# The last product of a fused attention and MLP kernel by Strassen's seven block products

**Profile.** One profiled execution on the slowest core, in us unless ns is written; L12 is line 12 of the kernel. 1 busy time (PEld: TensorE's weight loads), 2 busy tenths in 40 slices (PEclk: granted clock), 3 DMA queues, 4 the chain that ended last, 5 costly groups with the idle time before them and its releaser, 6 DMA issues.

```text
span 505.3 us, 8603 instructions
## 1 busy us (share of the span) xinstructions
PE 497.5 (98%) x3424; PEld 463.5 (92%) x3424; DVE 281.6 (56%) x632; ACT 218.7 (43%) x429; POOL 53.2 (11%) x69
## 2 busy tenths in 40 slices
PE   8889999999999999999999999999999999999997
PEld 7669999999999999999999999999889889989987
DVE  5765754555445245577766685786644643552501
ACT  6575532442334155263442624565644632551410
POOL 6585310201000000500000000000000000000000
PEclk9999999999999999999999999999999999999999
DMA  8999534112022021152312221122010010001001
GB/s 273 304 263 268 141 110 157 43 43 84 2 83 84 1 85 40 44 163 88 126 42 84 84 84 43 42 84 83 1 43 22 0 43 21 1 21 43 0 1 62
DMA packets 13127, 40.53 MB, mean 80 GB/s; under 512 B 1728, under 2 KB 2240, under 8 KB 13088
## 3 DMA queue, kind: packets, MB, share of 16 engines
q1 hardware_dynamic: 12656, 39.20, 24.9%
q10 hardware_dynamic: 432, 0.79, 0.4%
HBM read 36.84 MB, written 3.15 MB: 79 GB/s over the span
## 4 chain that ended last, share of the span: by engine, by line
PE 89%; DMA 5%; POOL 2%; DVE 1%; issue 1%; ACT 1%; SPq 0%; POOLq 0%; ACTq 0%; DVEq 0%
PE ps L977 78%; PE ps L1221 9%; DMA V<-in_V 3%; DMA wraw<-in_w 2%; PE ps L1032 1%; DMA vT<-in_vT 1%; PE ps L980 1%; POOL Vs L408 1%; POOL vwin L424 1%; DVE m2a_lo L828 0%; ACT m2a_hi L577 0%; POOL u_lo L432 0%; DVE s_sum L870 0%; ACT w_hi L577 0%; DVE yT L814 0%
## 5 line engine op out<-in xcount | busy, mean ns | idle before, releaser
L977 PE MATMUL ps<-h_hi,w_hi 128*128 128x384 f32 x256 | 87.2, 341 | 0.7 <-DVE yT L814 0.7
L977 PE MATMUL ps<-h_hi,w_lo 128*128 128x384 f32 x256 | 85.8, 335 | 0.0
L977 PE MATMUL ps<-h_lo,w_hi 128*128 128x384 f32 x256 | 85.8, 335 | 0.0
L977 PE MATMUL ps<-u_hi,w_hi 128*128 128x384 f32 x160 | 55.3, 345 | 0.0
L977 PE MATMUL ps<-u_hi,w_lo 128*128 128x384 f32 x160 | 53.7, 336 | 0.0
L977 PE MATMUL ps<-u_lo,w_hi 128*128 128x384 f32 x160 | 53.7, 336 | 0.0
L977 PEld LDWEIGHTS ps<-h_hi,w_hi 128*128 128x128 f32 x256 | 48.0, 188 | 2.5 <-issue 1.5
L977 PEld LDWEIGHTS ps<-h_lo,w_hi 128*128 128x128 f32 x256 | 48.1, 188 | 0.0
L977 PEld LDWEIGHTS ps<-h_hi,w_lo 128*128 128x128 f32 x256 | 48.0, 188 | 0.0
L560 ACT ACTIVATE h_hi<-ps 128x384 fp32r<-128x384 f32 x40 | 19.7, 492 | 62.7 <-PE ps L977 62.6
L809 DVE SCALAR_TENSOR_TENSOR h_lo<-ps,h_hi 128x384 fp32r<-128x384 f32 x40 | 22.3, 557 | 40.2 <-ACT h_hi L560 40.0
(11 more groups left out here) (140 smaller groups left out, 990.2 us busy)
## 6 DMA issues: line engine op xcount, KB each, us to landing
wraw<-in_w SPq DMA_DIRECT2D x42, 512.0 KB, 3.5
vwin<-in_vw SPq DMA_DIRECT2D x7, 580.5 KB, 12.1
kT<-in_kT SPq DMA_DIRECT2D x8, 400.0 KB, 8.8
vT<-in_vT SPq DMA_DIRECT2D x8, 384.0 KB, 10.1
out<-scratch SPq DMA_DIRECT2D x11, 256.0 KB, 2.0
qt<-in_qT SPq DMA_DIRECT2D x6, 384.0 KB, 11.4
vwin<-in_vw SPq DMA_DIRECT2D x1, 387.0 KB, 10.2
qt<-in_qT ACTq DMA_DIRECT2D x1, 384.0 KB, 7.8
```

The source lines that it names most:

```text
L977: return nc.tensor.matmul(o, lhsT, rhs, start=start, stop=stop)
```

**Timings so far.**

| what | before |
|---|---|
| time, median of 3 | 506.3 us |
| the profiled execution: time, span | 507.36 us, 505.3 us |
| TensorE matmul busy | 497.5 us (98%) |
| VectorE, ScalarE, GpSimd busy | 281.6, 218.7, 53.2 us |
| window 402 to 505.3 us: VectorE, ScalarE, GpSimd busy | 38.9, 34.1, 0 us |
| VectorE in the last stage: square (384), remainder (384), gating (512), (256) | 558, 559, 690, 425 ns |
| ScalarE in the last stage: ReLU (384), rounding (384), mixing (384), sigmoid (512) | 491, 525, 618, 593 ns |
| one weight part, issue to landing | 3.5 us |

**Task.**

```python
def _moe2_ref(x, mu_k, mu_r, w_k, w_v, w_r) -> np.ndarray:
    x_prev = np.concatenate([np.zeros((B, 1, D), dtype=np.float32), x[:, :-1, :]], axis=1)
    xk = mu_k * x + (1.0 - mu_k) * x_prev
    xr = mu_r * x + (1.0 - mu_r) * x_prev
    k = np.maximum(xk @ w_k, 0.0)
    v = k * k @ w_v
    r = 1.0 / (1.0 + np.exp(-(xr @ w_r)))
    return (r * v).astype(np.float32)
```

**Change tried.** The last stage goes in six steps of 256 tokens. The w_v product of a step is split in 2 x 2 blocks (128 tokens by 512 of d_ff, by 512 by 256 of w_v) and made of seven block products with 256 columns moving, instead of eight. GpSimd makes the four block sums of w_v once (`b_sums`) and the four sums of the squares in every step (`a_sums`); ScalarE and VectorE split them into high and low parts. Three sums of products are copied out of PSUM by ScalarE (`keep_v`) and completed by VectorE (`add_kept`). w_k and w_r have the same work, with 256 tokens a step; the mixing is done two rows at a time. The weight parts of w_v come in another order, and their `wraw` buffers are held until GpSimd has made its sums.

```diff
-LATE_AT = [0, 1, 4, 5]
+MOVE = 256
+STEPS = B * S // MOVE
-V_BANK = [7, 4, 5]
+R_BANK = 4
+V_BANK = {P1: 6, P6: 6, P7: 6, P4: 6, P2: 7, P5: 4, P3: 4}
...
-                parts += [m2_part(m) for m in (range(4), (), (), range(4, 10))[r]]
+                parts += [m2_part(m) for m in (range(4), (), (), (4, 5, 6, 8, 7, 9))[r]]
...
+                    if r == NQ - 1 and j >= 6:
+                        sp.wait_ge(bt_step, 4)
+                        sp.wait_ge(blo_done, 1 if j == 6 else 3)
+                        sp.dma_start(wraw[:, (n - 1) % 2, :], src).then_inc(w_in[(n - 1) % 2], 16)
+                    else:
+                        load_part(n, src)
...
+            def b_sums(j):
+                def b_add(n, x, y):
+                    nc.gpsimd.tensor_tensor(b_half(bt_sum[:, n, :], j), x, y, ALU.subtract).then_inc(bt_step, 1)
+                def raw(k, f):
+                    return wraw[:, k, :].rearrange("p (t n) -> p t n", t=2)[:, :, 256 * f:256 * f + 256]
+                def summed_b(n):
+                    return b_half(bt_sum[:, n, :], j)
+                pool.wait_ge(w_in[0], 16 * (20 + j))
+                pool.wait_ge(w_in[1], 16 * (20 + j))
+                b_add(X1, raw(0, 1), raw(0, 0))
+                pool.wait_ge(bt_step, 4 * j + 1)
+                b_add(X2, raw(1, 1), summed_b(X1))
+                pool.wait_ge(bt_step, 4 * j + 2)
+                b_add(X4, raw(1, 0), summed_b(X2))
+                b_add(X3, raw(1, 1), raw(0, 1))
+            def a_sums(k, j):
+                def block_of(n):
+                    return kk_t[:, 2 * j:2 * j + 2, 128 * n:128 * n + 128]
+                def summed_a(n):
+                    return as_sum[:, n, 256 * j:256 * j + 256].rearrange("p (i t) -> p i t", i=2)
+                def a_add(n, x, y, op):
+                    nc.gpsimd.tensor_tensor(summed_a(n), x, y, op).then_inc(a_step, 1)
+                pool.wait_ge(kk_done, 4 * k + 2 * j + 2)
+                a_add(A1, block_of(0), block_of(2), ALU.add)
+                pool.wait_ge(a_step, 8 * k + 4 * j + 1)
+                a_add(A2, summed_a(A1), block_of(1), ALU.subtract)
+                pool.wait_ge(a_step, 8 * k + 4 * j + 2)
+                a_add(A4, block_of(3), summed_a(A2), ALU.subtract)
+                a_add(A3, block_of(1), block_of(0), ALU.subtract)
+            pool.wait_ge(pr_done, 6 * NP)
+            b_sums(0)
+            b_sums(1)
+            for k in range(STEPS):
+                for j in range(2):
+                    a_sums(k, j)
...
+            def high_b(j):
+                for n in (B11, B21, B22):
+                    act.wait_ge(w_in[0 if n == B11 else 1], 16 * (20 + j))
+                    nc.scalar.activation(b_half(b_part(n, True), j), b_raw(n), ACT.Copy).then_inc(bhi_done, 1)
+            def high_bt(j, i):
+                act.wait_ge(bt_step, 4 * j + 2 * i + 2)
+                a = slice(512 * j, 512 * j + 512)
+                nc.scalar.activation(bt_hi[:, 2 * i:2 * i + 2, a], bt_sum[:, 2 * i:2 * i + 2, a], ACT.Copy)\
+                    .then_inc(bthi_done, 1)
+            def high_a(k, j, i):
+                act.wait_ge(a_step, 8 * k + 4 * j + 2 * i + 2)
+                nc.scalar.activation(of_sum(as_hi, 2 * i, 2, 2 * j, 2), of_sum(as_sum, 2 * i, 2, 2 * j, 2), ACT.Copy)\
+                    .then_inc(ahi_done, 1)
...
+                    high_b(0)
+                    high_bt(0, 0)
+                    high_bt(0, 1)
...
+            def squares(k, j):
+                act.wait_ge(g_done, 4 * k + j + 1)
+                nc.scalar.activation(relu_t[:, j % 2, :], bank(K_BANK[j]), ACT.Relu).then_inc(relu_done, 1)
+                act.wait_ge(kk_done, 4 * k + j + 1)
+                nc.scalar.activation(a_hi[:, j, :], kk_t[:, j, 128:512], ACT.Copy).then_inc(kkhi_done, 1)
+            def gates(k, t):
+                act.wait_ge(r_out, 2 * k + t + 1)
+                need(act, out_done[t], 16 * k)
+                nc.scalar.activation(gate[:, t, :], bank(R_BANK + t), ACT.Sigmoid).then_inc(gate_done, 1)
+            def keep_v(k, name, product, done):
+                act.wait_ge(v_out, NP * k + product + 1)
+                need(act, res_done, 4 * k)
+                nc.scalar.activation(kept_at(name), v_bank(product), ACT.Copy).then_inc(done, 1)
+            for k in range(STEPS):
+                more = k < STEPS - 1
+                squares(k, 0)
+                if k == 0:
+                    high_b(1)
+                squares(k, 1)
+                if k == 0:
+                    high_bt(1, 0)
+                squares(k, 2)
+                if k == 0:
+                    high_bt(1, 1)
+                else:
+                    high_a(k, 0, 0)
+                    high_a(k, 0, 1)
+                squares(k, 3)
+                if k == 0:
+                    high_a(k, 0, 0)
+                    high_a(k, 0, 1)
+                if more:
+                    mix_scale(k + 1, 0)
+                gates(k, 0)
+                high_a(k, 1, 0)
+                if more:
+                    mix_scale(k + 1, 1)
+                high_a(k, 1, 1)
+                gates(k, 1)
+                keep_v(k, "v1", P1, v1_copied)
+                if more:
+                    mix_high(k + 1, 0)
+                    mix_high(k + 1, 1)
+                keep_v(k, "vu", P6, vu_copied)
+                if more:
+                    mix_scale(k + 1, 2)
+                keep_v(k, "v5", P5, v5_copied)
+                if more:
+                    mix_scale(k + 1, 3)
+                    mix_high(k + 1, 2)
+                    mix_high(k + 1, 3)
...
+                        if k == 5:
+                            low_b(0)
+                        if k > 5:
+                            low_bt(0, k - 6)
...
+            def squares(k, j):
+                dve.wait_ge(relu_done, 4 * k + j + 1)
+                need(dve, a_step, 8 * (k - 1) + 4 * (j // 2) + 4)
+                nc.vector.scalar_tensor_tensor(out=kk_t[:, j, :], in0=bank(K_BANK[j]), scalar=0.0,
+                                               in1=relu_t[:, j % 2, :], op0=ALU.max, op1=ALU.mult).then_inc(kk_done, 1)
+                dve.wait_ge(kkhi_done, 4 * k + j + 1)
+                nc.vector.tensor_tensor(a_lo[:, j, :], kk_t[:, j, 128:512], a_hi[:, j, :].bitcast(f32), ALU.subtract).then_inc(kklo_done, 1)
+            def add_kept(k, name, product, copied, done):
+                dve.wait_ge(v_out, NP * k + product + 1)
+                dve.wait_ge(copied, k + 1)
+                nc.vector.tensor_tensor(kept_at(name), v_bank(product), kept_at(name), ALU.add).then_inc(done, 1)
+            def gated(k, t, lo, src):
+                dve.wait_ge(gate_done, 2 * k + 2)
+                g = gate[:, t, lo:lo + MOVE]
+                nc.vector.tensor_tensor(g, src, g, ALU.mult).then_inc(res_done, 1)
+            for k in range(STEPS):
+                more = k < STEPS - 1
+                squares(k, 0)
+                if k == 0:
+                    low_b(1)
+                squares(k, 1)
+                if k == 0:
+                    low_bt(1, 0)
+                squares(k, 2)
+                if k == 0:
+                    low_bt(1, 1)
+                else:
+                    low_a(k, 0, 0)
+                    low_a(k, 0, 1)
+                squares(k, 3)
+                if k == 0:
+                    low_a(k, 0, 0)
+                    low_a(k, 0, 1)
+                if more:
+                    mix_add(k + 1, 0)
+                low_a(k, 1, 0)
+                if more:
+                    mix_add(k + 1, 1)
+                low_a(k, 1, 1)
+                if more:
+                    mix_low(k + 1, 0)
+                    mix_low(k + 1, 1)
+                add_kept(k, "v1", P2, v1_copied, o11_sum)
+                dve.wait_ge(o11_sum, k + 1)
+                gated(k, 1, 0, kept_at("v1"))
+                if more:
+                    mix_add(k + 1, 2)
+                add_kept(k, "v5", P7, v5_copied, o22_sum)
+                dve.wait_ge(o22_sum, k + 1)
+                gated(k, 0, MOVE, kept_at("v5"))
+                if more:
+                    mix_add(k + 1, 3)
+                    mix_low(k + 1, 2)
+                add_kept(k, "vu", P3, vu_copied, o12_sum)
+                dve.wait_ge(o12_sum, k + 1)
+                gated(k, 1, MOVE, kept_at("vu"))
+                if more:
+                    mix_low(k + 1, 3)
+                dve.wait_ge(v_out, NP * k + P4 + 1)
+                gated(k, 0, 0, v_bank(P4))
...
-            for k in range(4):
-                pe.wait_ge(xs_lo, 8 * k + 4)
-                for f in range(8):
-                    if k == 0 and 0 < f < 4:
-                        pe.wait_ge(drained, (101, 103, 104)[f - 1])
-                    if f >= 4:
-                        pe.wait_ge(kk_done, 8 * k + f - 3)
-                    a = slice(128 * f, 128 * f + 128)
```

(184 more changed lines are left out.)

98 lines of the change are left out of this document (44 added, 54 removed).

**Predicted.** The prediction took the last stage to be bound by TensorE alone: 506.3 us before, less 9.9 us of TensorE work, plus 2.5 us of first-step waiting, gives 498.9, say 499 us; range 496 to 503.

**Outcome.** Run time stayed within half a per cent, up by 0.29%.

The changed kernel takes 508.14 us (median of 10 runs, 506.71 to 508.61) against 506.52 us of the kernel before in the same comparison: ratio 1.0029, 95% interval 1.0015 to 1.0042. It is slower by 0.3%, where 499 us was forecast. Inside the profiled executions the last stage is 1.1 us longer than before.

A forecast was written before the change was run, and what follows sets the result against it.

The forecast's parts named there:

- TensorE's sum: Last stage: w_k, w_r and w_v matmul times together fall from 165.3 to 155.4 us, 256 columns running no worse than 384.
- The fears for the steady steps: Steady steps: GpSimd, rounding and remainder need about 6 us within 5.5 us of w_r and 2.7 us of two products; met.
- the waiting in the first step: First step of the last stage: late w_v parts, then four sums with squares queued behind; 2 to 3 us of waiting.
- the other side: GpSimd and VectorE slow each other: third product waits 2 us or more each step, first step 6; about 508 us; slower 0.04.

**Why the prediction was wrong.**

Some words first. The last stage goes in six steps of 256 tokens. In each, TensorE makes w_k's blocks, w_r's blocks and then seven block products of w_v. The third of these products is the first that takes sums of w_v's blocks and sums of the squares. w_v's blocks and their sums are prepared once, in two halves, and that work runs into the first step.

**TensorE's sum was nearly right.** It said that 256 moving columns cost no more per column than 384, so that the stage falls from 165.3 to 155.4 us. The second, fourth and sixth steps last 25.9 us each, as computed. Nothing idles there. The fears for the steady steps (GpSimd late with the sums of squares, the third product waiting) did not come true: TensorE's waits in the last stage are two, both in the first step. The stage took 166.4 us, 11 us above that sum: 9.3 in the first step, 1.8 in two later ones.

**The step that failed is the waiting in the first step**, put at 2 to 3 us. It measured 9.3 us (35.2 us against 25.9). I had followed when the weight parts land and when the last square can be done, but never added up what stands ahead of the third product. Ahead of it VectorE was busy for 24.7 us in a window in which TensorE needs 19.1 us, against 12.2 us in the second step, and six short waits for ScalarE added 3.2 us. The parts are the squares and sums of the step itself, the remainders of w_v's blocks and of their sums, and the mixing of the next tokens. The third product started after 28.1 us instead of 19.1. With the second half of w_v's preparation left out on all engines it started after 19.7 us, the first step took 26.9 us and the kernel 499.35 us. This is the main cause: the preparation of w_v's blocks and sums inside the first step eats almost the whole gain of the seven products, and the second half of it alone makes 8.3 of the 9.3 us. That this run met the forecast 499 is in part luck: the forecast had 2 to 3 us of waiting in it, while the run had 0.5 us, and three steps of 26.8 us that the forecast did not have.

**A part of it is GpSimd beside VectorE.** A remainder of 512 elements takes 0.69 us alone and up to 1.77 us beside a sum of GpSimd. With GpSimd's sums of the second half left out, and VectorE's instructions of the same shapes kept, VectorE was busy 20.9 us and not 24.7 ahead of the third product; 3.1 of these 3.8 us lie where the sums had run. The first step took 2.6 us less, and the kernel 506.02 us. So this is 2.6 us of the 9.3. With ScalarE's and VectorE's splitting of those sums left out instead, GpSimd nearly as busy as ever (17.1 against 17.8 us), the first step took 3.2 us less and the kernel 504.72 us. No single part makes the loss; the amount does. The Trainium skill, "SBUF — State Buffer", section "Who interferes with whom", says that a VectorE instruction with two inputs in SBUF contends with a GpSimd instruction that reads SBUF, and that one with at most one SBUF input does not. The trace agrees: the square, with one input from PSUM, took 0.68 us beside GpSimd, the remainder 1.77.

**A better order of the queues did not help.** In the change TensorE waited 5.75 us for the fourth square's remainder, ahead of the first product, and 0.65 us ahead of the third. With the squares moved ahead of the splitting of the sums, the first wait fell to 2.6 us and the second grew to 3.3 us. The third product came 1.2 us sooner, a low clock behind it took that back, and the kernel took 508.34 us. With 24 matmuls added to keep TensorE busy, and the mixing and sigmoids moved behind what the third product needs, that product came 1.7 us sooner than with the added matmuls alone. Two later waits of 0.96 us took the place of that, and the kernel took 508.74 us.

**The low clock looked like a loss and was none.** After the idle 5.75 us TensorE ran the first two products at a granted clock of about half (0.56; 24 matmuls in 5.1 us in place of 2.7), which is 1.2 of 2.4 GHz. With 24 added matmuls that kept it busy through that wait, these products ran at full clock, the third started no sooner (28.3 us), and the kernel took 508.64 us. A slow stretch ahead of a wait costs only what it delays beyond the wait's end. Behind the wait it does cost: in that run the clock fell after 2.65 us of idle time, and the 36 matmuls behind it took 5.85 us in place of 4.32.

**Not explained: 1.8 us.** The third and the fifth step last 26.8 us each. No wait stands in them and the granted clock is 1.00; each matmul starts about 4.5 ns later than in the steps beside them, 0.1178 us in place of 0.1134 for 256 columns and 0.2335 in place of 0.2288 for 512. From the second step on it sets in and ends with a step's first matmul. But it is there before: in the first step of the change the matmuls behind the third product's first one start 0.118 us apart, and all six experiments show this too, once TensorE has waited. The last stage of the kernel before has no wait and no such stretch. The longer spacing is not bound to the new code, as earlier stages of both kernels have stretches of 0.177 us in place of 0.173 for 384 columns (before from 54 to 56 us, after from 63 to 65 us). In four of the six experiments it was the second, fourth and sixth step instead. That a wait brings it on is a guess; no run was made for it, and the cause stays open.

**The range and the other side.** 496 to 503 us did not hold 508.1, and a chance of 0.91 for faster was far too high. The worst case that I gave, 508 us, comes near the right time for the wrong reason: it took 2 us of waiting in every step and 6 in the first, where it is 9.3 in the first and none later. Nor does it add up. The kernel without any waiting would take 506.3 - 9.9 = 496.4 us, and with 6 us once and 2 us five times that is 512.4 us.

**What to carry to other kernels.**

When work per step gets smaller and its preparation is paid once, check the first step by itself: add up each engine's instructions ahead of the first matmul that needs them all, with the durations that they have beside GpSimd and with the short waits between the engines, and compare the sum with TensorE's time up to there. Here reordering the queues only moved the wait. What is left to try is to take work out of the window, to an earlier stage or to an idle engine; the runs here only left work out, and none moved it. Before a slow stretch is counted as lost, look at what the next wait was for: its end may not have moved.

**What was not expected of the hardware.**

- Remainders (two inputs in SBUF) stretch from 0.69 to 1.77 us for 512 elements beside GpSimd's sums, and back to 0.68 with those sums left out.
- After 5.75 us of idle time the granted clock over the first two products was 0.56; after 2.65 us of idle time, right behind products at 1.00, it was 0.71 over the next 5.8 us.
- Matmuls of 256 columns with nothing to wait for start 0.1134 or 0.1178 us apart in alternate steps, at a granted clock of 1.00. The longer distance was first seen behind a wait of TensorE in the first step, in all seven traces that have one.
